# The squared activation kept whole: square in place on VectorE, down projection as one float32 matmul a step

### Which function is being tuned?

```python
# layer 1: linear attention over 4 heads, features (S1 x) outer (S2 x) of 64 elements
kv = einsum('bhsf,bhsd->bhfd', k_p, v);  z = sum(k_p, axis=2)
attn = einsum('bhsf,bhfd->bhsd', q_p, kv) / (einsum('bhsf,bhf->bhs', q_p, z) + 1e-06)
# layer 2: x is attn with its heads side by side, x_prev is x shifted by one token
xk = mu_k * x + (1.0 - mu_k) * x_prev
xr = mu_r * x + (1.0 - mu_r) * x_prev
k = maximum(xk @ w_k, 0.0)            # 128 -> 1024 channels
v = k * k @ w_v                       # 1024 -> 128 channels
x = sigmoid(xr @ w_r) * v
# layer 3: gate with a mixing of tokens
h = maximum(x @ w_in, 0.0);  u, v = halves of h (512 channels each)
v_n = (v - mean(v)) / sqrt(var(v) + 1e-6)
v_s = einsum('ts,bsd->btd', w_spatial, v_n) + b_spatial
out = (u * v_s) @ w_out
```

### Which lines change?

One whole squared activation.

ScalarE writes relu into one float32 tile, VectorE squares that tile in place, and `down` is one matmul of float32 operands with the weight as it was loaded, where there were three of float32r parts. The two parts of the square (ScalarE's squares and VectorE's subtraction), the split of w_v at the start, and the list of steps whose second square ScalarE made are gone. VectorE's square stands in the slot of its own up projection, where it stood one slot later. Other semaphore counts follow.

```diff
@@ -86,9 +86,6 @@
 KV_MASK = (2, 0)
 
 V_SLOT = {SLOTS[t]: t for t in range(NT)}
-
-FIRST_ACT_SQUARES = (*range(UPS - 1),)
-ACT_SQUARES = (2, 4, 5, 6)
 
 HEAD = 2
 HEAD_LAG = 4
@@ -246,7 +243,7 @@
     ws_both = put("ws_both", [P, S], F32R)
     ws_bias = put("ws_bias", [P, S], F32R)
     wk = [put(f"wk_{x}", [P, FF], F32R) for x in ("hi", "lo")]
-    wv = [put(f"wv_{x}", [P, NFF, D], F32R) for x in ("hi", "lo")]
+    wv = put("wv", [P, NFF, D], F32)
     win = [put(f"win_{x}", [P, FF], F32R) for x in ("hi", "lo")]
     wout = [put(f"wout_{x}", [P, NC, D], F32R) for x in ("hi", "lo")]
     wr = [put(f"wr_{x}", [P, D], F32R) for x in ("hi", "lo")]
@@ -289,8 +286,7 @@
     kraw = put("kraw", [P, S], F32, at=k_at + 4 * (3 * H * FEAT + VROOM))
     assert 3 * H * FEAT + VROOM >= 3 * HALF
 
-    r, k2_lo = zip(*[value_and_lo(f"k2_{n}", [P, GMAX]) for n in range(3)])
-    k2_hi = [put(f"k2_hi{n}", [P, GMAX], F32R) for n in range(3)]
+    k2 = [put(f"k2_{n}", [P, GMAX], F32) for n in range(3)]
     xk_hi = put("xk_hi", [P, GMAX], F32R)
     xk_f, xk_lo = value_and_lo("xk", [P, GMAX])
     xr_at = cursor[0]
...
@@ -423,7 +418,7 @@
         load_kv(0)
         load_q(0, 0, 0)
         sp.dma_start(raw_wk[:, :], w_k).then_inc(sm["w_k"], 16)
-        sp.dma_start(raw_wv[:, :, :], w_v.rearrange("(j p) n -> p j n", p=P)).then_inc(sm["w_v"], 16)
+        sp.dma_start(wv[:, :, :], w_v.rearrange("(j p) n -> p j n", p=P)).then_inc(sm["w_v"], 16)
         sp.dma_start(raw_wr[:, :], w_r).then_inc(sm["w_r"], 16)
         sp.dma_start(raw_wout[:, :, :], w_out.rearrange("(j p) n -> p j n", p=P)).then_inc(sm["w_r"], 16)
         sp.dma_start(raw_win[:, :], w_in).then_inc(sm["w_in"], 16)
...
@@ -540,10 +535,6 @@
             act.wait_ge(sm["w_k"], 16)
             copy(wk[0][:, :], raw_wk[:, :]).then_inc(sm["whi"], 1)
 
-        def weight_v():
-            act.wait_ge(sm["w_v"], 16)
-            copy(wv[0][:, :, :], raw_wv[:, :, :]).then_inc(sm["whi"], 1)
-
         def weights_rest():
             act.wait_ge(sm["w_r"], 32)
             copy(wr[0][:, :], raw_wr[:, :]).then_inc(sm["whi"], 1)
@@ -630,17 +621,8 @@
                 n, e = tok(g)[1], i * UPS + g * NFF + j
                 pb = bank(("up", g, j))
                 wait(act, sm["down_used"], e - 2)
-                sc.activation(r[(g * NFF + j) % 3][:, 0:n], pb[:, 0:n], ACT.Relu) \
+                sc.activation(k2[(g * NFF + j) % 3][:, 0:n], pb[:, 0:n], ACT.Relu) \
                   .then_inc(sm["a_drained"], 1)
-
-            def square(g, j):
-                n = tok(g)[1]
-                b3 = (g * NFF + j) % 3
-                act.wait_ge(sm["a_drained"], a_use(i, ("up", g, j), kind)[1] + 1)
-                last = sc.activation(k2_hi[b3][:, 0:n], r[b3][:, 0:n], ACT.Square)
-                if g * NFF + j in (ACT_SQUARES if spatial else FIRST_ACT_SQUARES):
-                    last = sc.activation(r[b3][:, 0:n], r[b3][:, 0:n], ACT.Square)
-                last.then_inc(sm["k2_hi_set"], 1)
 
             def sigmoid(g):
                 n = tok(g)[1]
...
@@ -745,7 +726,6 @@
                         q_out(G, n, plan.take[j])
                     if j - 1 in plan.features:
                         qf_split(G, n, plan.features[j - 1])
-                square(g, j)
                 if spatial and not last_slot:
                     for unit in gated((g, j)):
                         gate_hi(unit)
@@ -823,11 +803,7 @@
 
         def weight_k():
             dve.wait_ge(sm["whi"], 1)
-            v_.tensor_tensor(wk[1][:, :], raw_wk[:, :], wk[0][:, :].bitcast(F32), ALU.subtract)
-
-        def weight_v():
-            dve.wait_ge(sm["whi"], 2)
-            v_.tensor_tensor(wv[1][:, :, :], raw_wv[:, :, :], wv[0][:, :, :].bitcast(F32), ALU.subtract) \
+            v_.tensor_tensor(wk[1][:, :], raw_wk[:, :], wk[0][:, :].bitcast(F32), ALU.subtract) \
               .then_inc(sm["wkv_lo"], 1)
 
         def stages(i, kind):
@@ -921,31 +897,11 @@
                     v_.tensor_copy(xT[:, 0:1], xT[:, n:n + 1]).then_inc(sm["x_prev"], 1)
 
 
-            def own_squares(at):
-
-                made = [[a not in by_act for a in range(UPS)] for by_act in (FIRST_ACT_SQUARES, ACT_SQUARES)]
-                mine = made[1] if spatial else made[0]
-                if at >= 0 and not mine[at]:
-                    return None
-                before = sum(made[0]) + (i - 1) * sum(made[1]) if spatial else 0
-                return before + (sum(mine[:at + 1]) if at >= 0 else 0)
-
-            def square(at):
-                n, e = tok(at // NFF % NG)[1], i * UPS + at
-                x = r[at % 3][:, 0:n]
-                if own_squares(at) is not None:
-                    dve.wait_ge(sm["k2_hi_set"], e + 1)
-                    v_.tensor_tensor(x, x, x, ALU.mult).then_inc(sm["k2_set"], 1)
-
-            def square_lo(at):
-                n, e = tok(at // NFF % NG)[1], i * UPS + at
-                if own_squares(at) is not None:
-                    dve.wait_ge(sm["k2_set"], own_squares(at))
-                else:
-                    dve.wait_ge(sm["k2_hi_set"], e + 1)
-                v_.tensor_tensor(k2_lo[at % 3][:, 0:n], r[at % 3][:, 0:n], f32(k2_hi[at % 3][:, 0:n]), ALU.subtract) \
-                  .then_inc(sm["k2_lo_set"], 1)
-
+            def square(g, j):
+
+                drained(("up", g, j))
+                x = k2[(g * NFF + j) % 3][:, 0:tok(g)[1]]
+                v_.tensor_tensor(x, x, x, ALU.mult).then_inc(sm["k2_set"], 1)
 
             def channel_out(ahead, g):
 
@@ -1017,7 +973,6 @@
                 kv_mask()
                 kv_split()
                 weight_k()
-                weight_v()
                 divide(0, n, 0)
                 divide(0, n, 1)
                 mix(0, n, 0, 0)
...
@@ -1066,16 +1019,13 @@
                     kv_mask()
                 if spatial and at == NT + 2:
                     value_lo(NT - 1)
-                if at > 0 or spatial:
-                    square(at - 1)
+                square(g, j)
                 if j == plan.mix_split and more(kind, g):
                     mix_lo(G, n, g + 1, 0)
                 if j - 1 in plan.features and more(kind, g):
                     q_features_lo(G, n, plan.features[j - 1])
                 if j == Y_LO and (spatial or g > 0):
                     channel_lo(g, (g - 1) % NG)
-                if at > 0 or spatial:
-                    square_lo(at - 1)
                 if j == plan.q_lo and (kind != "final" or g == 0):
                     q_split(G + 1, tok((g + 2) % NG)[1])
                 if j == 0:
@@ -1197,9 +1147,9 @@
                 n, e = tok(g)[1], i * UPS + at
                 if j == 0:
                     wait(pe, sm["y_set"], i * NG + g)
-                pe.wait_ge(sm["k2_lo_set"], e + 1)
-                three(Dn[:, 0:n], (wv[0][:, j, :], wv[1][:, j, :]), (k2_hi[at % 3][:, 0:n], k2_lo[at % 3][:, 0:n]),
-                      j == 0, j == NFF - 1).then_inc(sm["down_used"], 1)
+                pe.wait_ge(sm["k2_set"], e + 1)
+                mm(Dn[:, 0:n], wv[:, j, :], k2[at % 3][:, 0:n], start=j == 0, stop=j == NFF - 1) \
+                    .then_inc(sm["down_used"], 1)
 
             def receptance(g):
                 n = tok(g)[1]
@@ -1278,6 +1228,7 @@
                 attend(0, n, -1, 0)
                 attend(0, n, -1, 1)
                 pe.wait_ge(sm["wkv_lo"], 1)
+                pe.wait_ge(sm["w_v"], 16)
                 pe.wait_ge(sm["wlo"], 3)
                 return
             if kind == "last":
```

More of the change, by code:

```diff
@@ L322, in build @@
     raw_wk = stage("raw_wk", 0, [P, FF])
-    raw_wv = stage("raw_wv", 1, [P, NFF, D])
     raw_wr = stage("raw_wr", 2, [P, D])
@@ L342, in build @@
         whi wlo wsp_hi wsp_own wsp_lo sq_set sq_hi sq_lo cleared ones_set sk_set one_mu_set wkv_lo scalars_set
-        kv_hi_set q_hi qf_hi_set nd_out xk_hi xr_hi k2_hi_set y_hi_set vn_hi_set gt_hi_set ob_set
+        kv_hi_set q_hi qf_hi_set nd_out xk_hi xr_hi y_hi_set vn_hi_set gt_hi_set ob_set
         kp_set kv_masked kv_f_set kv_lo_set q_lo qf_set qf_lo_set den_inv x_set x_prev mix_a mix_b
-        xk_lo xr_lo k2_set k2_lo_set y_set y_lo_set bn_set mv_set vn_set gt_set gt_lo_set
+        xk_lo xr_lo k2_set y_set y_lo_set bn_set mv_set vn_set gt_set gt_lo_set
         var_eps rstd_set vn_lo_pool vn_lo_dve""".split()
@@ L459, in _ @@
         g_.memset(minus_half[:, :], -0.5).then_inc(sm["scalars_set"], 1)
+        pool.wait_ge(sm["whi"], 2)
+        g_.tensor_tensor(wr[1][:, :], raw_wr[:, :], wr[0][:, :].bitcast(F32), ALU.subtract).then_inc(sm["wlo"], 1)
         pool.wait_ge(sm["whi"], 3)
-        g_.tensor_tensor(wr[1][:, :], raw_wr[:, :], wr[0][:, :].bitcast(F32), ALU.subtract).then_inc(sm["wlo"], 1)
+        g_.tensor_tensor(win[1][:, :], raw_win[:, :], win[0][:, :].bitcast(F32), ALU.subtract).then_inc(sm["wlo"], 1)
         pool.wait_ge(sm["whi"], 4)
-        g_.tensor_tensor(win[1][:, :], raw_win[:, :], win[0][:, :].bitcast(F32), ALU.subtract).then_inc(sm["wlo"], 1)
```

(3 more changed lines are left out.)

### Where does the old version spend its time?

How to read it: one execution, slowest core, us unless ns; L and a number is a source line. 1 busy time by engine, 2 the same in 40 slices (tenths; PEclk the granted TensorE clock), 3 DMA queues, 4 the chain that set the end, 5 groups by cost and what they waited for, 6 DMA issues and landing times.

```text
span 554.9 us, 7909 instructions
## 1 busy us (share of the span) xinstructions
PE 479.6 (86%) x2640; PEld 454.8 (82%) x2640; DVE 356.4 (64%) x634; ACT 278.8 (50%) x603; POOL 117.3 (21%) x139
## 2 busy tenths in 40 slices
PE   4836668868889999988889999989599999899996
PEld 3735567757789999977879999968489999799996
DVE  6476897679984753679985643689884543684311
ACT  2357754788664333458563334378454433452211
POOL 1033892015530000005420000016410000281000
PEclk9998676879889999999899999999999999999999
DMA  9501811000020010010120100010000000000000
GB/s 258 178 24 42 246 24 30 0 24 2 28 83 1 1 44 2 15 35 0 45 65 0 28 14 0 14 36 1 1 1 0 15 1 16 12 2 0 15 15 12
DMA packets 13933, 18.48 MB, mean 33 GB/s; under 512 B 1360, under 2 KB 11984, under 8 KB 13904
## 3 DMA queue, kind: packets, MB, share of 16 engines
q1 hardware_dynamic: 12384, 13.09, 8.1%
q0 software_dynamic: 1376, 5.02, 2.7%
q10 hardware_dynamic: 144, 0.00, 0.0%
HBM read 15.88 MB, written 2.23 MB: 33 GB/s over the span
## 4 chain that ended last, share of the span: by engine, by line
PE 63%; DVE 18%; ACT 10%; issue 5%; POOL 1%; DMA 1%; SPq 0%; DVEq 0%; ACTq 0%
PE bank L1123 18%; PE bank L1125 17%; PE bank L1124 17%; PE bank L1157 4%; DVE k_lo L946 4%; DVE bn L970 2%; ACT k L633 2%; DVE val L980 2%; DVE den L894 2%; PE bank L1252 2%; PE bank L1253 1%; DVE qf_lo L887 1%; PE bank L1143 1%; DMA qraw<-qT 1%; DVE xk_lo L911 1%
## 5 line engine op out<-in xcount | busy, mean ns | idle before, releaser
L1123 PE MATMUL bank<-ws_hi,vn_hi 128*128 128x384 f32 (+1 forms) x384 | 127.9, 333 | 1.7 <-POOL vn_lo L511 1.2
L1125 PE MATMUL bank<-ws_hi,vn_lo 128*128 128x384 f32 (+1 forms) x384 | 126.9, 331 | 0.0
L1124 PE MATMUL bank<-ws_lo,vn_hi 128*128 128x384 f32 (+1 forms) x384 | 126.9, 330 | 0.0
L1123 PEld LDWEIGHTS bank<-ws_hi,vn_hi 128*128 128x128 f32 x384 | 72.9, 190 | 3.8 <-POOL vn_lo L511 2.1
L1124 PEld LDWEIGHTS bank<-ws_lo,vn_hi 128*128 128x128 f32 x384 | 72.9, 190 | 0.7
L1125 PEld LDWEIGHTS bank<-ws_hi,vn_lo 128*128 128x128 f32 x384 | 72.9, 190 | 0.0
L633 ACT ACTIVATE k<-bank 128x384 f32<-128x384 f32 (+1 forms) x96 | 45.0, 469 | 55.0 <-PE bank L1125 53.5
L504 POOL TENSOR_TENSOR rstd<-mv,scalars 128x1 f32<-128x1 f32 x36 | 8.2, 227 | 302.6 <-DVE mv L974 302.6
L665 ACT ACTIVATE u<-bank 128x384 f32<-128x384 f32 (+1 forms) x48 | 22.7, 473 | 84.5 <-PE bank L1125 84.4
L946 DVE TENSOR_TENSOR k_lo<-k,k_hi 128x384 fp32r<-128x384 f32 (+1 forms) x96 | 58.6, 614 | 2.4 <-ACT k L642 1.2
L531 ACT ACTIVATE gt_hi<-gt 128x384 fp32r<-128x384 f32 (+1 forms) x52 | 26.3, 506 | 52.1 <-PE bank L1125 35.4
(11 more groups left out here) (145 smaller groups left out, 1084.6 us busy)
## 6 DMA issues: line engine op xcount, KB each, us to landing
raw_ws<-wsT POOLq DMA_DIRECT2D x8, 544.0 KB, 6.2
qraw<-qT SPq DMA_DIRECT2D x16, 192.0 KB, 3.4
kraw<-kT SPq DMA_DIRECT2D x4, 544.0 KB, 4.6
vraw<-vx SPq DMA_DIRECT2D x4, 520.0 KB, 4.5
outT<-ob SPq DMA_DIRECT2D x8, 192.0 KB, 1.9
qraw<-qT SPq DMA_DIRECT2D x8, 160.0 KB, 3.0
outT<-ob SPq DMA_DIRECT2D x4, 160.0 KB, 1.8
raw_ws<-wsT POOLq DMA_DIRECT2D x2, 272.0 KB, 6.5
```

The source lines that it names most:

```text
L1123: mm(dst, w[0], x[0], start=start, stop=False)
L1124: mm(dst, w[0], x[1], start=False, stop=False)
L1125: return mm(dst, w[1], x[0], start=False, stop=stop)
```

### How fast was the old version?

| what | before |
|---|---|
| time, median of 3 runs | 554.42 us (553.18 to 557.13) |
| span of the profiled execution | 554.9 us |
| PE busy | 479.6 us (86%), 2640 matmuls |
| PEld busy (weight loads, beside PE) | 454.8 us (82%) |
| DVE (VectorE) busy | 356.4 us (64%) |
| ACT (ScalarE) busy | 278.8 us (50%) |
| POOL (GpSimd) busy | 117.3 us (21%) |

### What did the forecast say?

TensorE was taken to bound the stretches beside the spatial steps, VectorE the earlier ones, VectorE and ScalarE together the first sequence. 554.4 - 12 - 4 - 1 + 3 = 540.4, say 541 us; range 528 to 560.

### Faster or slower?

New time over old: 1.029, so slower.

The changed kernel took 572.12 us (median, 570.26 to 575.5) against 555.58 us before in the same measurement: a ratio of 1.029, with a 95% interval of 1.025 to 1.034. It is slower by 16.5 us, although VectorE and ScalarE have less to do.

What follows compares the result with a forecast made beforehand.

Steps and rivals of the forecast that it cites:

- slots 0 to 11 of the later sequences: Lean stretch, bound by VectorE: it gains about 0.52 us a step, 6.2 us a sequence; -12 us over three sequences.
- the 4 of 6.2 us: Lean stretch of each later sequence: of 6.2 us shed by VectorE, 4 were counted as reaching the end.
- The first sequence: VectorE and ScalarE share the limit; ScalarE sheds some 23 us, VectorE only about 2: counted as -4 us.
- The split of the weight at the start: Start of the kernel: the weight split is no longer made, counted as -1 us.
- TensorE's surplus: Three full stretches of 12 steps: the float32 matmul at 573 ns adds 0.07 us a step, +3 us.
- wide bounds: Down projection on TensorE: a float32 matmul of 384 columns costs between 166 and 980 ns; the middle, 573 ns, was used.
- The strongest way to the other side: Float32 matmul near 980 ns: 36 steps lose 17 us, lean stretches keep half their gain, 563 us; slower overall 0.20.

### Why was the prediction wrong?

The main cause: the changed kernel puts VectorE's square ahead of the statistics and the normalisation of the same slot, where it must wait for ScalarE's relu of that slot. VectorE runs its program in order, so all that stood behind the square waited too: VectorE stood idle for 76 us before the 96 squares. With the square moved behind that work, at the end of the same slot, the kernel took 548.9 us, and one slot later 549.0 us, against 572.1 us as changed. The place costs 23 us, and turns a gain of 1% into a loss of 3%.

- The prediction said that slots 0 to 11 of the later sequences are bound by VectorE, that it sheds 6.2 us in each of the three, and that 4 us of these reach the end: -12 us. This is the step that failed. These slots became 10.4 us longer (139.6 to 150.0 us). (A slot is the work around one step of 128 channels.) With the square one slot later and all else as changed, the same slots took 127.1 us, 12.5 us less than before, so the forecast's size comes out at the right place; since the 4 of 6.2 us were not worked out from anything, that is in part luck. What it left out is the order. The sum went by what each engine no longer does, and the diff's other half, that the square moves from one slot later into its own slot, was not priced.

- Why the place costs so much there: a serial round. VectorE's normalisation of the values of the third layer releases vn_hi, ScalarE's float32r copy of them; the next relu stands behind vn_hi in ScalarE's order, the square waits for the relu, and the next normalisation stands behind the square. With the relu put ahead of vn_hi on ScalarE alone the kernel took 563.8 us: 8.4 of the 23 us came back. The rest of the wait stayed, in part now for TensorE's up projection, and went only when VectorE's own order was changed.

- How it reaches the end: TensorE stands idle where it needs VectorE's late results, and then runs at a lower granted clock. In one place it waited 3.85 us for xk_lo, the low part of the next group's input, and took 5.62 us for the slot behind it at a granted clock of 0.70; with the square one slot later the same 22 matmuls took 4.09 us at 1.00. Of the 22.9 us that slots 0 to 11 of the later sequences lost by the place, 11.6 are idle time of TensorE and 11.4 longer busy time on the same instructions, at a granted clock of 0.88 to 0.93 instead of 0.98 to 1.00. The prediction had no term for the clock.

- Within the same round the square collided with GpSimd. vn_hi releases vn_lo too, GpSimd's subtraction for the low part of the values, so the relu and vn_lo come together; in two slots read from the trace the square ended 0.42 us after vn_lo did. The squares took 81.9 us in all, against 51.4 us one slot later. The collision is the smaller part: with ScalarE's relu put ahead the squares took 61.1 us and the kernel 563.8 us, with the square last in its slot 60.4 us and 548.9 us, so that 15 of the 23 us go with the order at nearly equal time in the squares. The rest isn't separated, for each edit of the order moved both.

- The first sequence was put at -4 us, since ScalarE sheds 23 us there. It came out at +3.7 us (84.0 to 87.7), at 83.9 us with the square one slot later, and at 81.3 us with the square last in its own slot. So the place costs 4 to 6 us here too, though this sequence has no third layer beside it, and so no round through vn_hi: VectorE stood 16.3 us at its squares here as changed, and less than 1 us in either of the other two. Whether ScalarE's lighter load is worth anything stays open: nothing in the one run, 2.7 us against before in the other, each from one profile.

- The split of the weight at the start was put at -1 us. The first up projection began 0.1 us earlier. But with the same start code it began at 35.9 us in one profile and at 31.5 us in another, so a term of 1 us can't be read here.

- TensorE's surplus was put at +3 us, from 573 ns for a float32 step, the middle of wide bounds. A step takes 0.64 us instead of 0.54 where TensorE is hardly ever idle (slots 12 to 23 of the later sequences), and these stretches became 4.3 us longer; with three float32r matmuls in the changed kernel they went back to the 215.0 us of before. The size was nearly right, for a bad reason: the bounds took a row of a float32 matmul for a whole matmul, where each one is recorded as two. The Trainium skill, "FP8 and Floating Point Precision", section "TensorE Precision Notes", has true FP32 at four passes. The trace is near that: 0.64 us for 384 columns is 3.6 times the 0.18 us of one float32r matmul of that width (0.54 us for three).

- The strongest way to the other side was said to be a matmul near 980 ns, for 563 us. That didn't happen, and in slots 0 to 11 of the later sequences the matmul cost nothing (127.1 us with it, 127.4 us with three float32r ones, the square one slot later in both). The kernel was slower by another way, which was not among the rivals.

With the square one slot later the prediction's terms, as its profile has them, add up to -12.5 (slots 0 to 11) - 0.1 (first sequence) - 0.3 (start) + 4.3 (matmul) = -8.6 us. The spans of the two profiled executions differ by 8.1 us (554.9 to 546.8), the medians by 6.3 (555.3 to 549.0).

### What carries over to other kernels?

When a diff moves an instruction in the program of an in-order engine, price the move before the work: find what the instruction waits for at its new place, and what stands behind it. A wait costs the whole engine, and if the awaited result itself hangs, through another engine's order, on what stands behind the wait, each step becomes a serial round. A consumer of another engine's result goes last in its slot, or a slot later; here that was worth 23 us, while removing 23 us of VectorE's and 56 us of ScalarE's busy time gained nothing without it. Idle time just before an instruction, that was absent before, points to such a place; it isn't its price, for with ScalarE's relu ahead of vn_hi it fell only from 76 to 67 us while the kernel became 8.4 us faster.

### What did the runs show of the hardware?

- The two VectorE squares read here that fell on GpSimd's subtraction vn_lo (1.3 us) weren't slowed a little, they waited: they ended 0.42 us behind the end of vn_lo, whether they had begun 0.13 us (270.79) or 0.29 us (274.80) after it, and took 1.58 and 1.41 us instead of 0.55. The Trainium skill, "SBUF — State Buffer", section "SBUF: two separate sides", says that a VectorE operation with two SBUF inputs and a GpSimd operation that reads SBUF share a pair of ports, which the one that starts first holds for its whole instruction; these two squares agree with that.
- Such a collision moves rather than vanishes: with the squares one slot later VectorE's normalisation of the values (L936) took 0.89 us on average, as in the kernel before (0.88); one read there began inside vn_lo (249.43 to 250.70), took 1.16 us and ended at 250.99. In the changed kernel the normalisations took 0.73 us:

```profile
L936 DVE TENSOR_SCALAR val<-val,mv,rstd 128x512 f32<-128x512 f32 x36 | 26.1, 725 | 4.1 <-POOL rstd L501 2.4
```

- A float32 matmul of 384 columns shows as two instructions and took 0.64 us in a full stretch, only 0.10 us more than three float32r ones.
- TensorE's granted clock fell behind its own waits. Behind the wait of 3.85 us for xk_lo in the changed kernel it was 0.50 (282.49 to 284.49 us), the lower of two levels, and one float32r matmul of 384 columns followed another after 0.32 us (282.95 to 283.27); ahead of the wait, at 1.00 (275.50 to 277.50), it was 0.17 us (275.73 to 275.90). So a wait of VectorE's can cost more than the time that TensorE stands idle.
